# Two reciprocals moved to SBUF, MLP 1 started in other PSUM banks, and second-layer groups reordered

**Profile.** The page is one execution under the profiler, slowest core; times in us unless marked ns, Lnnn a source line. Parts: engine busy times, 40 slices in busy tenths (PEclk is TensorE's granted clock), DMA queues, the critical chain, the costliest instruction groups (busy, mean ns, idle before and its releaser), DMA issues.

```text
span 1371.4 us, 20533 instructions
## 1 busy us (share of the span) xinstructions
PE 1294.2 (94%) x6016; PEld 1055.2 (77%) x6016; DVE 1146.9 (84%) x1749; ACT 1211.0 (88%) x1954; POOL 986.4 (72%) x717
## 2 busy tenths in 40 slices
PE   0999999999999999999999999999999999999977
PEld 0778778778878778778778878778788778887865
DVE  6978888788897878888788898878888787888798
ACT  2478999989899898999989899898999989899987
POOL 6598687777868678687777868677687767845532
PEclk9999999999999999999999999999999999999999
DMA  8300000010000000000010000000000010000000
GB/s 201 110 1 33 1 15 31 11 32 11 32 0 11 32 11 32 5 19 19 11 32 11 32 0 11 32 11 32 11 30 2 11 32 12 1 1 12 1 12 12
DMA packets 12256, 31.57 MB, mean 23 GB/s; under 512 B 1220, under 2 KB 7490, under 8 KB 11712
## 3 DMA queue, kind: packets, MB, share of 16 engines
q1 hardware_dynamic: 11936, 31.19, 7.4%
q10 hardware_dynamic: 288, 0.00, 0.0%
HBM read 24.89 MB, written 6.29 MB: 23 GB/s over the span
## 4 chain that ended last, share of the span: by engine, by line
DVE 31%; issue 26%; POOL 20%; PE 10%; ACT 10%; DMA 1%; POOLq 1%; DVEq 0%; ACTq 0%; SPq 0%
POOL g_lo L261 7%; DVE hid L560 7%; DVE work L553 6%; POOL prod L179 5%; DVE work L566 5%; POOL mix_sum L167 5%; DVE work L633 5%; PE acc L436 4%; DVE work L629 4%; POOL work L276 2%; ACT L343 2%; ACT g L338 1%; DMA work<-in_moe_w_in 1%; ACT g_hi L306 1%; ACT work L366 1%
## 5 line engine op out<-in xcount | busy, mean ns | idle before, releaser
L276 POOL TENSOR_TENSOR work<-work 128x512 f32<-128x512 f32 x256 | 331.0, 1293 | 206.9 <-ACT work L366 204.1
L261 POOL TENSOR_TENSOR g_lo<-g,g_hi 128x512 fp32r<-128x512 f32 x256 | 332.8, 1317 | 154.5 <-ACT g_hi L306 152.5
L436 PE MATMUL acc<-down,work 128*128 128x192 f32 x2048 | 391.1, 334 | 30.0 <-DVE work L566 27.9
L436 PEld LDWEIGHTS acc<-down,work 128*128 128x128 f32 x2048 | 334.3, 190 | 93.0 <-DVE work L566 76.3
L409 PE MATMUL hid<-in_hi,up_hi 128*128 128x512 f32 x512 | 240.9, 470 | 16.6 <-DVE in_tail L504 5.9
L595 DVE TENSOR_TENSOR g<-hid,g 128x512 f32<-128x512 f32 x256 | 171.3, 687 | 95.5 <-ACT g L338 94.5
L629 DVE TENSOR_TENSOR work<-work,hid 128x512 f32<-128x512 f32 x256 | 175.2, 684 | 69.5 <-ACT work L362 69.5
L306 ACT CAST g_hi<-g 128x512 fp32r<-128x512 f32 x256 | 157.6, 615 | 73.5 <-DVE g L595 73.5
L366 ACT ACTIVATE work<-work,slope 128x512 f32<-128x512 f32 x256 | 207.8, 812 | 0.0
L411 PE MATMUL hid<-in_hi,up_lo 128*128 128x512 f32 x512 | 204.2, 399 | 0.0
L410 PE MATMUL hid<-in_lo,up_hi 128*128 128x512 f32 x512 | 204.0, 398 | 0.0
(11 more groups left out here) (70 smaller groups left out, 1898.9 us busy)
## 6 DMA issues: line engine op xcount, KB each, us to landing
x_rows<-in_x SPq DMA_DIRECT2D x14, 960.0 KB
out<-res SPq DMA_DIRECT2D x16, 384.0 KB, 2.3
work<-in_moe_w_in SPq DMA_DIRECT2D x2, 1024.0 KB, 9.8
work<-in_moe_w_in SPq DMA_DIRECT2D x4, 512.0 KB, 12.7
taps<-in_weight_gen SPq DMA_DIRECT2D x16, 112.0 KB, 2.0
work<-in_moe_w_out SPq DMA_DIRECT2D x1, 1536.0 KB, 23.9
down<-in_moe_w_out SPq DMA_DIRECT2D x1, 1536.0 KB, 9.6
x_rows<-in_x SPq DMA_DIRECT2D x1, 768.0 KB
```

Of the source, the lines that this page charges most:

```text
L261: nc.gpsimd.tensor_tensor(g1_lo[:, cc, :], g1[:, cc % G_SLOTS, :], g1_hi[:, cc, :].bitcast(F32), ALU.subtract).then_inc(lo1_ready, 1)
L276: nc.gpsimd.tensor_tensor(quad[:, jj % W_SLOTS, :], quad[:, jj % W_SLOTS, :], lin[:, jj % A_SLOTS, :], ALU.mult).then_inc(q_ready, 1)
L436: mm = nc.tensor.matmul(acc2[:, t // 2, t % 2 * D:(t % 2 + 1) * D], acts[:, t * P:(t + 1) * P], down2[:, c, :], start=(c == 0 and t % 2 == ...
```

**Starting point.**

| of the kernel before | |
|---|---|
| median time | 1373.6 us |
| the profiled execution's own time | 1373.2 us |
| its span | 1371.4 us |
| granted TensorE clock, mean | 0.997 |
| TensorE matmul busy (PE) | 1294.2 us (94%) |
| ScalarE busy (ACT) | 1211.0 us (88%) |
| VectorE busy (DVE) | 1146.9 us (84%) |
| GpSimd busy (POOL) | 986.4 us (72%) |
| PE idle before L436 (second down projection), for L566 on DVE | 27.9 us, 45 times, longest 1.6 us |
| ACT idle before L306 (first half of the split), for L595 on DVE | 73.5 us, 64 times |
| one down projection of MLP 1 on PE, start to next start (666.03 to 667.20) | 1.17 us |
| ACT table loads that open the first half of two blocks in sequence | at 653.59 and 735.59 us |

**Computes.**

```python
w = np.exp(weight_gen - np.max(weight_gen, axis=-1, keepdims=True))
w = w / (np.sum(w, axis=-1, keepdims=True) + 1e-09)          # 7 taps per token and head
x = causal_mix(x, w)                                         # (8192, 192)
h = x @ w_in1                                                # (8192, 2048)
x = (h - np.tanh(h)) @ w_out1                                # (8192, 192)
h = x @ w_in2                                                # (8192, 2048)
P = a[0] + a[1] * h + a[2] * h * h + a[3] * h * h * h
Q = 1.0 + np.abs(b[0]) * np.abs(h) + np.abs(b[1]) * h * h
out = (P / (Q + 1e-6)) @ w_out2                              # (8192, 192)
```

**Change tried.** The reciprocals of the last two chunks of a half stay in place in `lin` (SBUF), where they were in PSUM banks 2 and 3; the GpSimd mixing steps are spread otherwise over the chunks, with none after the last chunk of a half. MLP 1 begins a half in bank 2, then 3, 0 and 1, where it began in bank 0. The three second-layer groups left over from a half stand behind the first, third and fourth hidden groups (before: first, second, third). In the second stage a down projection of MLP 1 stands ahead of the hidden group of MLP 2, where it stood behind it. The result is copied out of PSUM by VectorE after the first stage, where ScalarE did it inside that stage.

```diff
...
 MIX_SHARE = 3
-MIX_FIRST = 5
+MIX_FIRST = 6
 G_SLOTS = 4
...
     assert K - 1 == LOOK and TB == 512 and D1 == 64 and S % RUN == 0 and NC == 2 * HALF
-    assert MIX_STEPS - 1 == 12 and MIX_STEPS - MIX_FIRST == HALF
+    assert MIX_STEPS - 1 == 12 and MIX_FIRST == HALF - 2
...
-        def first_half_bank_free(n, half, cc):
+        def first_bank(cc):
+
+            return hid[:, (cc + 2) % 4, :]
+
+        def first_bank_free(n, half, cc):
...
             if cc < 2:
-                return num_ready, blk * NC + done - 2 + cc + 1
-            return g2_ready, blk * NC + done - 2 + cc - 2 + 1
+                return g2_ready, blk * NC + done - 3 + cc
+            return num_ready, blk * NC + done - 3 + cc
+
+        def reciprocal_of(c):
+
+            return hid[:, 2 + c % 2, :] if c % HALF < HALF - 2 else lin[:, c % A_SLOTS, :]
...
                 for half in range(2):
-                    if half == 1 and known(n, 1, NB - 1):
-                        mix_step_of(nc.gpsimd, n + 1, MIX_STEPS - 1)
                     for cc in range(HALF):
...
                             first_low(n, half, cc)
+                    if half == 0 and known(n, 1, NB - 1):
+                        mix_step_of(nc.gpsimd, n + 1, MIX_FIRST)
                     for cc in range(HALF):
...
                             first_low(n, half, HALF - 1)
-                        if half == 0 and known(n, 1, NB - 1) and cc >= 1:
-                            mix_step_of(nc.gpsimd, n + 1, MIX_FIRST + cc - 1)
-                        if half == 1 and known(n, 0, NB - 2) and cc >= HALF - MIX_FIRST:
-                            mix_step_of(nc.gpsimd, n + 2, cc - (HALF - MIX_FIRST))
+                        if half == 0 and known(n, 1, NB - 1) and 1 <= cc < HALF - 1:
+                            mix_step_of(nc.gpsimd, n + 1, MIX_FIRST + cc)
+                        if half == 1 and known(n, 0, NB - 2) and 1 <= cc < HALF - 1:
+                            mix_step_of(nc.gpsimd, n + 2, cc - 1)
...
                 nc.scalar.copy(in_tail[1][0:D1, :], acc1[0:D1, 1, :]).then_inc(split2_hi, 1)
-
-            def result(n):
-                act.wait_ge(down2_done, (n - 1) * NC)
-                wait(act, stored, 16 * (n - 2))
-                nc.scalar.copy(res[:, :].rearrange("p (i t) -> p i t", i=2),
-                               acc2[:, :, 0:2 * D]).then_inc(res_ready, 1)
...
                             wait(act, lo1_ready, i - G_SLOTS + 1)
-                            nc.scalar.activation(g1[:, cc % G_SLOTS, :], hid[:, cc % 4, :],
+                            nc.scalar.activation(g1[:, cc % G_SLOTS, :], first_bank(cc),
                                                  ACT.Tanh).then_inc(tanh_ready, 1)
...
                             taps_exp(n + 2)
-                        if half == 0 and has2(n - 2) and not last(n) and cc == 4:
-                            result(n)
...
                             middle_high(n + 1)
-                        if half == 0 and cc == 2 and last(n):
-                            result(n)
                         if has1(n) and has2(n - 1) and cc == 0:
...
                             act.wait_ge(ln_done, j)
-                            if 1 <= cc <= 2:
-                                if has1(n):
-                                    act.wait_ge(g1_ready, n * NC + half * HALF + 6 + cc)
-                                else:
-                                    act.wait_ge(g2_ready, j - 2)
+                            if 1 <= cc <= 2 and has1(n):
+                                act.wait_ge(g1_ready, n * NC + half * HALF + 4 + cc)
                                 if half == 1 and has1(n + 1):
                                     act.wait_ge(in1_ready, n + 2)
-                            else:
+                            elif 1 <= cc < HALF - 1:
                                 act.wait_ge(g2_ready, j - 2)
-                            nc.scalar.activation(hid[:, 2 + (cc - 1) % 2, :], lin[:, jo, :], ACT.Exp,
+                            nc.scalar.activation(reciprocal_of(jj - 1), lin[:, jo, :], ACT.Exp,
                                                  scale=-1.0).then_inc(rec_ready, 1)
...
                             if cc < 4:
-                                s, count = first_half_bank_free(n, half, cc)
+                                s, count = first_bank_free(n, half, cc)
                                 wait(pe, s, count)
...
                                 pe.wait_ge(up_rest_ready, 2)
-                            up(0, half * HALF + cc, hid[:, cc % 4, :], hid1_ready)
-                        if has2(left) and not last(n) and cc < LAG2:
-                            down2_chunk(left, left_c - LAG2 + cc)
+                            up(0, half * HALF + cc, first_bank(cc), hid1_ready)
+                        if has2(left) and not last(n) and cc in (0, 2, 3):
+                            down2_chunk(left, left_c - LAG2 + (0, 2, 3).index(cc))
                     if isinstance(n, int) and n == 0 and half == 0:
...
                         c = half * HALF + cc
+                        if has1(n):
+                            if cc < 2:
+                                mlp1_down(n, half, cc)
+                            if cc == 2:
+                                mlp1_down(n, half, 2)
+                            if 2 <= cc < HALF - 2:
+                                mlp1_down(n, half, cc + 1)
                         if has2(n - 1):
...
                             elif has1(n):
-                                pe.wait_ge(g1_ready, n * NC + half * HALF + 5 + cc)
+                                pe.wait_ge(g1_ready, n * NC + half * HALF + 7 + cc)
                             else:
...
                             up(1, c, hid[:, cc % 2, :], hid2_ready)
-                        if has1(n):
-                            if cc < 2 or cc == HALF - 1:
-                                mlp1_down(n, half, cc)
-                            if 1 <= cc < HALF - 2:
-                                mlp1_down(n, half, cc + 1)
+                        if has1(n) and cc == HALF - 1:
+                            mlp1_down(n, half, cc)
                         if half == 1 and cc == 0 and has1(n + 1):
-                            pe.wait_ge(g1_ready, n * NC + NC)
+                            pe.wait_ge(g1_ready, n * NC + HALF + 6)
                             pe.wait_ge(mixed_ready, n + 2)
...
                 q = quad[:, c % W_SLOTS, :]
-                nc.vector.scalar_tensor_tensor(out=q, in0=q, scalar=Q0 * Q_SCALE, in1=hid[:, 2 + c % 2, :], op0=ALU.add,
+                nc.vector.scalar_tensor_tensor(out=q, in0=q, scalar=Q0 * Q_SCALE, in1=reciprocal_of(c), op0=ALU.add,
                                                op1=ALU.mult).then_inc(newton_done, 1)
...
                 dve.wait_ge(num_ready, blk * NC + c + 1)
-                r = hid[:, 2 + c % 2, :]
+                r = reciprocal_of(c)
                 nc.vector.scalar_tensor_tensor(out=r, in0=num[:, c % S_SLOTS, :], scalar=neg[:, 0:1], in1=r,
...
                 nc.vector.scalar_tensor_tensor(out=num[:, c % S_SLOTS, :], in0=quad[:, c % W_SLOTS, :], scalar=-2.0,
-                                               in1=hid[:, 2 + c % 2, :], op0=ALU.add,
+                                               in1=reciprocal_of(c), op0=ALU.add,
                                                op1=ALU.mult).then_inc(g2_ready, 1)
+
+            def result(n):
+                dve.wait_ge(down2_done, (n - 1) * NC)
+                wait(dve, stored, 16 * (n - 2))
+                nc.vector.tensor_copy(res[:, :].rearrange("p (i t) -> p i t", i=2),
+                                      acc2[:, :, 0:2 * D]).then_inc(res_ready, 1)
...
                             dve.wait_ge(tanh_ready, i + 1)
-                            nc.vector.tensor_tensor(g1[:, cc % G_SLOTS, :], hid[:, cc % 4, :], g1[:, cc % G_SLOTS, :],
+                            nc.vector.tensor_tensor(g1[:, cc % G_SLOTS, :], first_bank(cc), g1[:, cc % G_SLOTS, :],
                                                     ALU.subtract).then_inc(g1_ready, 1)
...
                         taps_scale(n + 2)
+                    if half == 0 and has2(n - 2) and not last(n):
+                        result(n)
                     for cc in range(HALF):
                         c = half * HALF + cc
+                        if last(n) and half == 0 and cc == LAG2:
+                            result(n)
                         if has2(n - 1):
...
```

**After the run.** The kernel needs nearly the same time, 0.27% more.

The changed kernel takes 1377.0 us (median of 7 runs, 1374.26 to 1379.48), the kernel before 1373.6 us (median of 7): a ratio of 1.0027 with a 95% interval of 1.0017 to 1.0036. The forecast was 1343 us.

A forecast was written before the change was run, and what follows sets the result against it. Bound by a loop through TensorE, ScalarE and VectorE, none full. Wait 0.77 us plus copy about 0.25 us gives 1.0 us per half, in some 30 halves 30 us of 1373.6: 1343 us, range 1325 to 1370 us.

The forecast's parts named there:

- the removed wait: Start of each half, TensorE waiting for VectorE before the last-but-one chunk's second-layer group: 0.77 us lost per half, expected to go.
- The copy of the result: Every second half, 0.80 us leaves ScalarE for an idle VectorE: about 0.25 us per half averaged, 0.40 us at most.
- MLP 2's first hidden group: Second stage: comes behind a 1.17 us down projection and needs later banks; expected to be hidden.
- the whole row is earlier: Reason given, with ScalarE's table load, why the 1.17 us down projection ahead of MLP 2 would be hidden.
- The strongest way to slower: Down projection ahead of MLP 2 delays ScalarE's second stage by 1.17 us against 0.77 us gained: 1386 us; slower 0.10.

**Why the prediction was wrong.**

The forecast was 30 us faster; the kernel became 3.4 us slower. **The main cause: in the second stage the change puts MLP 1's down projections ahead of MLP 2's hidden groups, which makes ScalarE wait about 0.56 us for the sixth group in nearly every half, and this costs as much as the removed wait brings.** With the order alone put back, from the third chunk on, the changed kernel took 1363.09 us for 1377.0 us; with the order alone put into the kernel before, that took 1386.26 us for 1372.76 us. (In that last kernel the order is changed from the fourth chunk on.) That is 13.9 and 13.5 us for the order; the removed wait brought 13.6 us. Per half, in 30 halves, the forecast had 0.77 us for the wait, 0.25 us for a copy and nothing for the order; measured are 0.45 us, nothing, and 0.46 us of cost.

*TensorE waits for VectorE at the start of each half, ahead of the second-layer group of the last chunk but one, "so 0.77 us are lost per half", and the change removes this: the wait went, but its worth per half was wrong.* A wait of the engine with the most busy time was taken for time on the path. With the left-over second-layer groups put back behind the first, second and third hidden group, so that TensorE waits again, the changed kernel took 1390.58 us, 13.6 us more; 0.77 us in 30 halves would be 23 us. In a second half the first stage is held by TensorE's hidden groups: before, ScalarE waited 0.98 us for one:

```profile
700.86 0.60 ACT L338 ACTIVATE g<-hid 128x512 f32<-128x512 f32 x1 [0.98 <-PE hid L413]
```

This stage went from 13.31 us to 11.49 or 12.51 us, and is 13.09 us with the left-over groups put back; so the wait is worth 1.60 us in 5 and 0.58 us in 8 of the 13 blocks whose VectorE handles later taps there (the last section tells what parts them). In a first half the first stage is held by a chain that the change leaves as it was. VectorE's subtraction of the fourth chunk waits for a tanh behind ScalarE's work on the output of MLP 1, and then VectorE has three operations of its own on that output between the subtractions. VectorE's timeline in the kernel before:

```profile
661.00 0.69 DVE L595 TENSOR_TENSOR g<-hid,g 128x512 f32<-128x512 f32 x1 [1.31 <-ACT g L338]
...
666.34 0.69 DVE L595 TENSOR_TENSOR g<-hid,g 128x512 f32<-128x512 f32 x1 [0.59 <-ACT g L338]
```

and in the changed kernel:

```profile
662.45 0.69 DVE L600 TENSOR_TENSOR g<-hid,g 128x512 f32<-128x512 f32 x1 [1.27 <-ACT g L340]
...
667.79 0.69 DVE L600 TENSOR_TENSOR g<-hid,g 128x512 f32<-128x512 f32 x1 [0.59 <-ACT g L340]
```

From the fourth chunk to the eighth it takes 5.34 us in both, although the hidden groups come earlier in the second. The stage went from 13.25 to 12.97 us, and most of that goes with the order: with the order alone put into the kernel before it takes 13.04 us, and in the changed kernel with the order put back 13.17 us. With the left-over groups put back, so that TensorE waits again, it takes 13.01 us, so the removed wait is worth less than 0.1 us there.

*The copy of the result, moved from ScalarE to VectorE, was to bring 0.25 us per half: it brought none.* It left ScalarE inside that same VectorE-held stretch, and ScalarE then waited for VectorE instead (a wait of 0.77 us that the kernel before does not have). With the copy back on ScalarE the stage took 12.96 us, as without it (12.97 us). At the end of the program VectorE's copy holds TensorE for 2.48 us; that part is 1.3 us longer than with ScalarE's copy.

*MLP 2's first hidden group "comes behind a down projection of 1.17 us … I expect that to be hidden": the step that failed.* For the first group it is true: the first operation on it starts 1.30 us behind the table load in the changed kernel and 1.29 us before. But the order was changed for the later chunks as well, and the prediction's "the whole row is earlier" ends at the first second-layer group, which waits for VectorE: it starts 9.21 us behind ScalarE's table load before, 9.22 us now. From there the sixth hidden group had 5.01 us of work ahead of it and now has 6.31 us, one down projection more. Counted from the table load its last matmul starts 1.18 us later; ScalarE's first operation on it starts 0.70 us later, and by so much the stage gets longer. So ScalarE had some 0.5 us of slack there (1.18 less 0.70), not enough. With the order put back, in the changed kernel, the wait is gone there and the second stages are 0.66 us shorter.

*The strongest way to slower*, to 1386 us, named this very order, but as a delay at the start of the second stage of 1.17 us against a gain of 0.77 us. The cost sits at the sixth group, and cost and gain are both smaller; that they nearly cancel was not foreseen.

The other parts make the removed wait possible, and together bring nothing else inside a block. The kernel before with the order alone and the changed kernel with the left-over groups put back differ in the banks, the place of two reciprocals, the mixing steps, the copy and the first three down projections, and a block takes 82.91 us in one and 82.90 us in the other.

What is left of the difference is at the ends: the part behind the last table load is 2.8 us longer, the first second stage starts 0.7 us later, and the blocks between are 1.4 us shorter in the profiled execution (1185.73 us from the first load of a second stage to the last, for 1187.08 us). Of the 2.8 us, 1.3 us go with the copy, and 0.5 to 0.9 us with the order (0.5 us more with the order alone, 0.9 us less with it put back); what the rest comes from was not tried.

**What to carry to other kernels.**

An earlier start is worth only as much as lasts to the next place where the engine's queue waits for another engine; look for that place, and count what the new order puts between it and the next instruction that somebody waits for. When work is put ahead of other work to fill one gap, limit the new order to that gap: here the first three down projections put ahead were free (with these alone ahead the second stages took 27.28 and 28.23 us, for 27.25 and 28.19 us before), and the last three, put ahead alone, cost 13.5 us, as much as the removed wait brought. The changed kernel without the costly part of the order took 1363.09 us, 0.9929 of the kernel before. And ask of a wait in each stage separately whether the consumer of the engine that waits was waiting too.

**What the runs showed of the hardware that was not expected.**

One VectorE subtraction with both inputs in SBUF (128x224, the tap weights less their maximum) takes 1.15 or 1.16 us in the 13 blocks of the kernel before in which it falls into a second half's first stage, but one of two times in the changed one, while GpSimd makes its subtractions of about 1.3 us back to back. Timelines of VectorE and GpSimd, changed kernel, two blocks:

```profile
704.60 0.39 DVE L510 TENSOR_TENSOR taps<-taps,tap_stat 128x224 f32<-128x224 f32 x1
704.60 1.55 POOL L269 TENSOR_TENSOR g_lo<-g,g_hi 128x512 fp32r<-128x512 f32 x1
...
949.46 1.32 POOL L269 TENSOR_TENSOR g_lo<-g,g_hi 128x512 fp32r<-128x512 f32 x1
949.47 1.56 DVE L510 TENSOR_TENSOR taps<-taps,tap_stat 128x224 f32<-128x224 f32 x1
```

It took 0.39 us in 5 and about 1.56 us in 8 of the 13 blocks, and the first stage around it 11.49 us in the same 5 and 12.51 us in the same 8. In all 13 it starts within 0.03 us of a GpSimd subtraction. Where VectorE's is short, that one of GpSimd takes 1.53 to 1.55 us; where VectorE's is long, 1.31 or 1.32 us. So the two start almost at the same instant and one of them gets longer, and which one decides over 1 us per block. In the kernel before, VectorE's starts 0.39 us behind one of GpSimd (703.69 and 703.30), and the time is 1.15 or 1.16 us each time. The runs of the changed kernel spread over 5.2 us, and those with the copy back on ScalarE, which show both times too, over 6.0 us; those of the kernel before spread over 1.4 us. That would fit, though only one execution of each was profiled. The Trainium skill, "SBUF — State Buffer", section "Who interferes with whom", says that a VectorE instruction with two SBUF inputs contends with a GpSimd instruction that reads SBUF. The Trainium skill, the same page, section "Summary: rules for kernel authors", says that the second one to issue is blocked until the first finishes. The 1.17 us between the two times, a little less than one GpSimd subtraction, agrees with that.

VectorE's three operations on the reciprocals that now lie in SBUF took 0.69, 0.74 and 0.69 us at 654.42 us, as with PSUM (0.68, 0.75 and 0.69 us); GpSimd stood idle from 653.87 us on, so nothing of that contention shows there. The copy of 128x768 out of PSUM takes VectorE 0.95 us and ScalarE 0.80 us.
